# Transposes of 128-row slabs split into two 64-row halves that write two PSUM banks

### What is the reference?

```python
def _attn_ref(q, k, v, w_phi):                    # batch 4, heads 8, seq 576, head_dim 64, 128 features
    def phi(x):
        proj = np.einsum('bhsd,df->bhsf', x, w_phi)
        proj = proj - np.max(np.abs(proj), axis=-1, keepdims=True)
        return np.concatenate([np.exp(proj), np.exp(-proj)], axis=-1)
    q_p, k_p = (phi(q), phi(k))
    kv = np.einsum('bhsf,bhsd->bhfd', k_p, v)
    z = np.sum(k_p, axis=2)
    num = np.einsum('bhsf,bhfd->bhsd', q_p, kv)
    den = np.einsum('bhsf,bhf->bhs', q_p, z)[..., None] + 1e-06
    return num / den
# then x = heads side by side (4, 576, 512); gate = sigmoid(causal conv of x, 5 taps);
# y = (gate * (x @ w_val)) @ w_out; then each token goes to one of 8 experts: p[e] * (relu(y @ w1[e]) @ w2[e])
```

### What was edited?

Every transpose of a 128-row slab becomes two, of rows 0 to 63 and of rows 64 to 127. Each multiplies by a 64 x 64 part of the identity and writes 64 columns, the first half into bank 0 and the second into bank 1 of one two-bank tile `turn2`. So a bank now holds one half of every slab, and the reads out of PSUM take other views of it: `exp_q` reads one bank at a time, `exp_q_mixed` and `read_x` both. The eight q slabs are one group instead of two; the previous x, its mixed slab and the mixed q slab are another one instead of two. There are two counts of `turned` and `turn_read` a step instead of four. In front of each group (in `turn_q` and `turn_x`) stands an increment of a new semaphore `let_on`, which nobody waits for, behind the group's waits. ScalarE reads the x part before it takes the exponentials of the mixed q slab. The loops stay as they are.

```diff
--- before.py
+++ after.py
@@ -59,9 +59,10 @@
     SLABS = G + 1
     KVW = D + 1
     VW = MIX * KVW + 2 * KVW
-    TURNS = 4
+    TURNS = 2
     PROJ = 3
     HALO = TAPS - 1
+    QMIX = (FULL + 1) * HALF
     LG = 3
     LGW = 32
     SEG = S + HALO
@@ -214,7 +215,8 @@
 
     ctx = ExitStack()
     with ctx:
-        turn_ps = [ctx.enter_context(nc.psum_tensor(f"turn{i}", [P, 512], F32)) for i in range(2)]
+        turn2 = ctx.enter_context(nc.psum_tensor("turn2", [P, 2, 512], F32))
+        turn_ps = [turn2[:, i, :] for i in range(2)]
         pair_ps = ctx.enter_context(nc.psum_tensor("pair_ps", [P, 2, 512], F32))
         mix_ps = ctx.enter_context(nc.psum_tensor("mix_ps", [P, 512], F32))
         num_ps = ctx.enter_context(nc.psum_tensor("num_ps", [P, 2, 512], F32))
@@ -244,6 +246,7 @@
         num_ok = sem("num_ok")
         den_ok = sem("den_ok")
         normed = sem("normed")
+        let_on = sem("let_on")
         conv_step = sem("conv_step")
         woutt_in = sem("woutt_in")
         wog_made = sem("wog_made")
@@ -304,7 +307,7 @@
 
         def x_turned(n):
 
-            return TURNS * n + 7 if n + 1 < PAIRS else ALL_TURNS
+            return TURNS * n + 4 if n + 1 < PAIRS else ALL_TURNS
 
         CONSTS = 23
         LOOPS = 2
@@ -619,43 +622,38 @@
 
         @block.tensor
         def _(pe):
-            def number_of(n, j):
-
-                return n.times(TURNS, j - 1) if n.k or not isinstance(n.loop, int) else min(j, 2)
-
-            def bank_free(number):
-
-                if not (isinstance(number, int) and number < 2):
-                    pe.wait_ge(turn_read, number - 1)
-
-            def turn_q(n, j):
-
-                bank = turn_ps[j]
+            def banks_free(n, group):
+
+                if not (isinstance(n.loop, int) and n.k == 0 and group == 0):
+                    pe.wait_ge(turn_read, n.times(TURNS, group))
+
+            def turn_halves(src, at):
+
+                for h in range(2):
+                    rows = slice(h * HALF, (h + 1) * HALF)
+                    ins = nc.tensor.transpose(turn2[:, h, at:at + HALF], src[rows], ident[rows, rows])
+                return ins
+
+            def turn_q(n):
+
                 pe.wait_ge(shifted_ok, n.times(PROJ, 3))
-                bank_free(number_of(n, j))
-                for s in range(FULL):
-                    ins = nc.tensor.transpose(bank[:, s * P:(s + 1) * P], shifted[:, SLABS + 1 + j * FULL + s, :], ident[:])
+                banks_free(n, 0)
+                pe.sem_inc(let_on, 1)
+                for s in range(MIX):
+                    ins = turn_halves(shifted[:, SLABS + 1 + s, :], s * HALF)
                 ins.then_inc(turned, 1)
 
-            def turn_x(n, number, bank):
+            def turn_x(n):
 
                 pe.wait_ge(normed, n.times(1, 1))
-                bank_free(number)
-                for s in range(FULL):
-                    ins = nc.tensor.transpose(bank[:, s * P:(s + 1) * P], xo[:, s * P:(s + 1) * P], ident[:])
-                ins.then_inc(turned, 1)
-
-            def turn_x_mixed(bank):
-                return nc.tensor.transpose(bank[:, P:2 * P], xo[:, FULL * P:(FULL + 1) * P], ident[:])
-
-            def turn_mixed(n, first):
-
-                bank = turn_ps[1]
-                pe.wait_ge(turn_read, 2) if first else bank_free(number_of(n, 3))
-                ins = nc.tensor.transpose(bank[:, 0:P], shifted[:, SLABS + mixed_at(n), :], ident[:])
-                if not first:
-                    ins = turn_x_mixed(bank)
-                ins.then_inc(turned, 1)
+                pe.sem_inc(let_on, 1)
+                for s in range(FULL + 1):
+                    ins = turn_halves(xo[:, s * P:(s + 1) * P], s * HALF)
+                return ins
+
+            def turn_mixed(n):
+
+                return turn_halves(shifted[:, SLABS + mixed_at(n), :], QMIX)
 
             def product(dst, x, w, first, last):
 
@@ -715,12 +713,12 @@
 
             def numerators(n, first):
                 pe.wait_ge(kvz_ok, n.times(1, 1))
-                pe.wait_ge(turn_read, number_of(n, 1) + 1)
+                pe.wait_ge(turn_read, n.times(TURNS, 1))
                 if not first:
                     pe.wait_ge(normed, n.times(1))
                 for g in range(G):
                     if g == MIX:
-                        pe.wait_ge(turn_read, number_of(n, 3) + 1)
+                        pe.wait_ge(turn_read, n.times(TURNS, 2))
                     bank, at = (0, FULL) if g == MIX else (g // FULL, g % FULL)
                     for f in range(2):
                         for a in range(2):
@@ -735,17 +733,17 @@
                 first = isinstance(n.loop, int) and n.k == 0
                 if left >= 1:
                     project_k(n + 1)
-                for j in range(2):
-                    turn_q(n, j)
+                turn_q(n)
                 for f in range(2):
                     sum_kv(n, f)
                 if first:
                     make_wog()
                 if left >= 1:
                     project_q(n + 1)
+                banks_free(n, 1)
                 if not first:
-                    turn_x(n + (-1), number_of(n, 2), turn_ps[0])
-                turn_mixed(n, first)
+                    turn_x(n + (-1))
+                turn_mixed(n).then_inc(turned, 1)
                 if left >= 2:
                     project_mixed(n + 2)
                 if first:
@@ -807,9 +805,8 @@
                 for i in range(2 * CT):
                     val(b, i)
                     if b == 0 and i == 1:
-                        turn_x(Step(0, PAIRS - 1), ALL_TURNS - 2, turn_ps[0])
-                        bank_free(ALL_TURNS - 1)
-                        turn_x_mixed(turn_ps[1]).then_inc(turned, 1)
+                        banks_free(Step(0, PAIRS), 0)
+                        turn_x(Step(0, PAIRS - 1)).then_inc(turned, 1)
             pe.wait_ge(gated_ok, B * 2 * CT)
 
 
@@ -1003,14 +1000,17 @@
 
         @block.scalar
         def _(act):
-            def number_of(n, j):
-                return n.times(TURNS, j - 1) if n.k or not isinstance(n.loop, int) else min(j, 2)
-
-            def exp_q(n, j):
-                at, w = (j * FULL, FULL) if j < 2 else (MIX, 1)
+            def exp_q(n):
+                for h in range(2):
+                    for f, sign in ((0, 1.0), (1, -1.0)):
+                        ins = nc.scalar.activation(q_phi[:, f, 0:MIX, h * HALF:(h + 1) * HALF],
+                                                   turn2[:, h, :].rearrange("p (s x) -> p s x", x=HALF), ACT.Exp, scale=sign)
+                return ins
+
+            def exp_q_mixed(n):
                 for f, sign in ((0, 1.0), (1, -1.0)):
-                    ins = nc.scalar.activation(q_phi[:, f, at:at + w, :].rearrange("p s x -> p (s x)"),
-                                               turn_ps[min(j, 1)][:, 0:w * P], ACT.Exp, scale=sign)
+                    ins = nc.scalar.activation(q_phi[:, f, MIX, :].rearrange("p (h x) -> p h x", h=2),
+                                               turn2[:, :, QMIX:QMIX + HALF], ACT.Exp, scale=sign)
                 return ins
 
             def read_kv(n):
@@ -1024,12 +1024,13 @@
                 return x_t[rows, c, bass.ds(b, 1), HALO + at:HALO + at + w].rearrange("p b s -> p (b s)")
 
             def read_x(n):
-                return nc.scalar.copy(x_into(n, slice(0, P), 0, FULL * P), turn_ps[0][:, 0:FULL * P])
+                return nc.scalar.copy(x_into(n, slice(0, P), 0, FULL * P).rearrange("p (s h x) -> p h s x", h=2, x=HALF),
+                                      turn2[:, :, 0:FULL * HALF].rearrange("p h (s x) -> p h s x", x=HALF))
 
             def read_x_mixed(n):
                 for h in range(2):
                     rows = slice(h * HALF, (h + 1) * HALF)
-                    ins = nc.scalar.copy(x_into(n, rows, FULL * P, HALF), turn_ps[1][rows, P + h * HALF:P + (h + 1) * HALF])
+                    ins = nc.scalar.copy(x_into(n, rows, FULL * P, HALF), turn2[rows, h, FULL * HALF:(FULL + 1) * HALF])
                 return ins
 
             def exp_k(n):
@@ -1041,21 +1042,17 @@
 
             def step(n, last=False):
                 first = isinstance(n.loop, int) and n.k == 0
-                for j in range(2):
-                    act.wait_ge(turned, number_of(n, j) + 1)
-                    exp_q(n, j).then_inc(turn_read, 1)
+                act.wait_ge(turned, n.times(TURNS, 1))
+                exp_q(n).then_inc(turn_read, 1)
                 read_kv(n)
                 if first:
                     act.wait_ge(wog_made, 1)
                     nc.scalar.copy(wogt[:], num_ps[:, 0, 0:P]).then_inc(wog_ok, 1)
+                act.wait_ge(turned, n.times(TURNS, 2))
                 if not first:
-                    act.wait_ge(turned, number_of(n, 2) + 1)
-                    read_x(n + (-1)).then_inc(turn_read, 1)
-                act.wait_ge(turned, number_of(n, 3) + 1)
-                ins = exp_q(n, 2)
-                if not first:
```

(12 more changed lines are left out.)

### What did one profiled run look like?

How to read it: one execution, slowest core, us unless ns; L and a number is a source line. 1 busy time by engine, 2 the same in 40 slices (tenths; PEclk the granted TensorE clock), 3 DMA queues, 4 the chain that set the end, 5 groups by cost and what they waited for, 6 DMA issues and landing times. The chain is left out here.

```text
span 528.5 us, 13344 instructions
## 1 busy us (share of the span) xinstructions
PE 509.0 (96%) x5386; PEld 431.4 (82%) x5386; DVE 304.2 (58%) x492; ACT 262.1 (50%) x450; POOL 220.2 (42%) x224
## 2 busy tenths in 40 slices
PE   6998999999999999999998999999999999999993
PEld 5897999999999998678886777888887777888872
DVE  5686878889887654386515657522375568522231
ACT  3565676676785331553625556322555557422330
POOL 3079999999999950437610011001101102100001
PEclk9999999999999999999999999999999999999998
DMA  8465474655500000007579398211382876111101
GB/s 290 143 226 189 138 233 149 211 182 151 190 32 1 1 1 0 1 1 241 219 249 340 107 338 317 89 40 40 101 296 53 346 287 257 41 40 41 54 24 44
DMA packets 31351, 75.34 MB, mean 143 GB/s; under 512 B 4159, under 2 KB 4415, under 8 KB 31296
## 3 DMA queue, kind: packets, MB, share of 16 engines
q1 hardware_dynamic: 25600, 60.37, 33.9%
q0 software_dynamic: 3104, 9.46, 4.6%
q10 hardware_dynamic: 2592, 4.74, 3.1%
HBM read 57.46 MB, written 17.55 MB: 142 GB/s over the span
## 5 line engine op out<-in xcount | busy, mean ns | idle before, releaser
L568 POOL TENSOR_TENSOR gate<-gate,tap 128x576 f32<-128x576 f32 x64 | 93.2, 1456 | 5.3
L612 POOL DMA_INDIRECT out_rows<-o_sb,meta_cur x18 | 18.6, 1034 | 151.9 <-DVE o_sb L1450 151.9
L1437 DVE TENSOR_TENSOR h_t<-pair_ps,h_t 128x512 fp32r<-128x512 f32 x36 | 24.9, 690 | 88.4 <-ACT h_t L1177 88.4
L662 PE MATMUL turn<-wts,h_t 128*128 128x512 f32 x144 | 60.0, 417 | 0.7 <-issue 0.7
L662 PE MATMUL num_ps<-wts,y_t 128*128 128x512 f32 x144 | 59.5, 413 | 1.1 <-PEq L999 1.1
L663 PE MATMUL turn<-wts,h_t 128*128 128x512 f32 x144 | 57.0, 396 | 0.0
L663 PE MATMUL num_ps<-wts,y_t 128*128 128x512 f32 x144 | 56.9, 395 | 0.0
L664 PE MATMUL turn<-wts,h_t 128*128 128x512 f32 x144 | 56.8, 395 | 0.0
L664 PE MATMUL num_ps<-wts,y_t 128*128 128x512 f32 x144 | 56.8, 395 | 0.0
L1211 DVE TENSOR_REDUCE absmax<-pair_ps 128x8 f32<-128x1024 f32 x31 | 38.0, 1225 | 28.9 <-PE pair_ps L671 28.8
L1169 ACT ACTIVATE h_sb<-num_ps 128x512 f32<-128x512 f32 x36 | 21.6, 599 | 65.7 <-PE num_ps L664 65.7
(11 more groups left out here) (212 smaller groups left out, 1119.6 us busy)
## 6 DMA issues: line engine op xcount, KB each, us to landing
ring<-in_w SPq DMA_DIRECT2D x36, 512.0 KB, 7.1
stage<-in_w SPq DMA_DIRECT2D x28, 512.0 KB
kq_t<-in_kq SPq DMA_DIRECT2D x15, 576.0 KB, 6.2
sorted_rows<-padrow SPq DMA_DIRECT2D x9, 771.0 KB, 5.7
v_sb<-in_v_aug SPq DMA_DIRECT2D x16, 325.0 KB, 3.3
ysl<-sorted_rows ACTq DMA_DIRECT2D x18, 257.0 KB
wout_t<-in_w_out_t SPq DMA_DIRECT2D x1, 1024.0 KB, 8.7
wval_sb<-in_w_val SPq DMA_DIRECT2D x1, 1024.0 KB, 10.1
```

What stands on the lines that cost most here:

```text
L568: nc.gpsimd.tensor_tensor(g, g, tap[:, t % 2, :], ALU.add).then_inc(conv_step, 1)
L662: nc.tensor.matmul(dst, x[0], w[0], start=first, stop=False)
L1437: V.tensor_tensor(parts[1], proj_ps[half][:], parts[0].bitcast(F32), ALU.subtract).then_inc(ht_ok, 1)
```

### How fast was the old version?

| | before |
|---|---|
| device time, median of 3 | 529.83 us |
| span of the profiled execution | 528.5 us |
| PE (matmul) busy | 509.0 us, 96% |
| PEld (weight load) busy | 431.4 us, 82% |
| DVE busy | 304.2 us, 58% |
| ACT busy | 262.1 us, 50% |
| POOL busy | 220.2 us, 42% |

### Faster or slower?

Run time went up by 2.7%.

The changed kernel takes 545.3 us (median of six runs, 542.3 to 551.1) where the kernel before takes 530.2 us: a ratio of 1.027 (95% interval 1.0246 to 1.0294), slower by some 15 us. The run of 551.1 us was in a slower state, which some executions of a kernel show, and the ratio leaves it out. The profiled execution has a span of 545.4 us against 528.5 us.

What follows compares the result with a forecast made beforehand. The tensor engine was taken to set the pace of the attention steps, 9.16 us each. Cheaper transposes saved 4.7 us, increments and waits took back about 1 us: 3.7 us less, 526.1 us, range 520.5 to 532.5.

Steps and rivals of the forecast that it cites:

- what its transposes shed in one of the 16 steps the program sheds too, unless another engine takes over: Attention steps: the tensor engine sets the pace, 9.16 us a round without an idle stretch, so its savings shorten the kernel.
- The saving: Transposes, 14 slabs a step, about 224 in all: a pair of halves is 0.021 us cheaper than a slab, 4.7 us less.
- The strongest case against it: Transposes: both halves' weight loads run one after the other, 0.122 us a pair instead of 0.108; 4 us added, 534 us.
- The wait for the normalised rows: Turning of x: it waits for rows ending at 56.14 us and starts at 56.36, so q transposes can use only 0.2 us.
- The increments: Tensor engine's queue: 32 increments, with waits no longer riding on a transpose, guessed to cost about 1 us.

### Why was the prediction wrong?

It forecast 526.1 us, 3.7 us faster; the kernel took 545.3 us, some 15 us slower, and lies far outside the range.

**Main cause: TensorE ran out of instructions.** Idle time in which TensorE waited for nothing that the profile shows rose from 1.7 to 21.2 us before 175 us. In straight code these holes lie whole multiples of 256 of TensorE's records apart (a record is a weight load, a matmul, or a register or semaphore instruction), and each of those above 0.4 us ends 1.3 to 1.6 us behind a 16,384-byte transfer of code. The runs that kept the halves and changed the code's supply or its use show it. With TensorE's loop body cut from four steps to two, so that the repeats need no new code, the changed kernel took 529.8 us. With 14.8 us of useless matmuls added it took 2 us more only, and the holes shrank to 8.7 us. With 7.2 MB of padding stores moved away from most of the attention it took 538.7 us.

**The account.** Each operation's distance to the next is compared with the same distance in an undisturbed step. The holes cost 22.7 us where they cost 1.9 us before: 20.8 us more. The clock was at the lower of its two levels (1.2 instead of 2.4 GHz) in three stretches, 13.6 us together, each at or behind a hole of 2.4 us or more; the work in them took 5.6 us longer, a projection 1.97 us instead of 1.16. The turning of x came 0.4 to 0.6 us late in four steps, 1.9 us. Waits for a transfer and for ScalarE add some 2.5 us. Against it, the step's own work fell from 9.16 to 8.19 us: 0.42 us from the first of the eight q slabs to the sums of kv (1.02 became 0.60), 0.34 us from the turning of x to the mixed projection (0.80 became 0.46), and 0.1 us at each of two projections in front of transposes (1.09 became 0.99). That is about 15 us in all. 20.8 + 5.6 + 1.9 + 2.5 - 15 is 15.8 us; the attention got 16.2 us longer.

**The step that failed: "what its transposes shed in one of the 16 steps the program sheds too, unless another engine takes over".** It took for granted that TensorE's instructions are always there, and put missing code at nothing. The step did shed its 0.97 us, no other engine took over, and still 20.8 us of holes came on top. The kernel before gave two hints that were read past: 1.7 us of "issue" idle in the middle of the sums of kv, and the row of an instruction queue with 39 packets. With 410 records in 9.16 us a block of 256 lasts 5.7 us. In the changed kernel an undisturbed step has 429 records in 8.19 us, a block lasts 4.9 us, and that is where the holes open in straight code.

**The loop.** A third to a half of the loss is the loop's. With TensorE's loop written out the changed kernel took 540.7 us and had no hole of 6 us at the jump; with work added to the steps that hole stayed, 5.0 us long. Before, the second turn loaded no code at all; the body grew from about 1640 to 1743 records, and then it was loaded again. Whole slabs with 26 extra increments a step, so that the body was about as long as with the halves, had a hole of 3.0 us at the jump too, at a much slower pace, which speaks for the body's length. Where between the two lengths the limit lies, and what sets it, is open.

**The saving was put too low.** The sum gave 0.108 us to a whole slab and 0.087 us to a pair of halves, 0.021 us less, 4.7 us in all. The 0.108 us is the weight load's row. The matmuls of whole slabs took 1.02 / 8 = 0.128 us each, and those of a pair of halves 0.60 / 8 = 0.075 us; the weight loads of a pair took 0.079 us. With the shorter projections in front of them the work fell by about 15 us. The strongest case against it, that the weight loads of two halves follow one another and a pair takes 0.122 us, did not happen: the kernel got slower, but not for that reason.

**The wait for the normalised rows was right, and it binds.** The prediction gave 0.2 us a step as what the q transposes could use. With the two-step loop TensorE stood there 0.25 to 0.4 us in every step, and the step was 8.8 us instead of the 8.2 us of its work; with x turned behind the mixed projection that wait went and the step was 8.5 us.

**A cap that was missed.** Even with the code there, little could be had. GpSimd convolves the 16 pairs back to back at 9.6 us each, and later 10.0 to 11.6, longer than a step of 9.16 us, and the last batch of value products needs its end. With the two-step loop and x turned later the attention ended 5.6 us earlier than before; TensorE then waited 2.3 us for that end and ran 3.4 us at the lower clock, and the kernel took 530.2 us, as before the change. With the last convolution moved to VectorE on top it took 528.7 us (ratio to before 0.9954, 0.9919 to 0.999): the wait and the slow clock were gone, VectorE's extra operations cost about 1.5 us. The same move made the kernel before slower, 534.1 us, so there GpSimd did not hold TensorE. GpSimd's share, 9 in most slices of the attention, was on the page, and the prediction did not ask what it sets.

**The increments** were charged with about 1 us together with the waits. With three of them a step around whole slabs the kernel took 532.2 us, a ratio of 1.0011 (0.9988 to 1.0035); nothing contradicts the guess, and they are not what cost 15 us.

### What carries over to other kernels?

Before making small matmuls shorter or more numerous, work out how long the engine takes for 256 of its records, and look whether "issue" idle is already there. Here 5.7 us a block left one hole of 1.7 us, and at 4.9 us a block, with large transfers running, the code came too late again and again. A loop body that stays with the engine is worth more than it looks, and it can be tested by changing the body alone. And before a stage is shortened, look for an engine with a full share that runs behind it (here a convolution of 9.6 us a pair beside steps of 9.16 us): once the stage is shorter, its end may no longer be what the next one waits for.

### What did the hardware show that was not expected?

- Two half transposes in different rows of the array cost less than a whole one: 16 of them take 0.63 us of weight loads against 0.86 us for 8 whole ones, and 0.60 against 1.02 us until the next operation starts.
- A transfer of code takes about 1 us (at the jump 2.0), and TensorE goes on 1.3 to 1.6 us after its end. Holes of 2 to 3 us moved with large stores when these were moved.
- A loop body of about 1640 records of TensorE ran a second turn without loading code; one of 1743 records loaded it again.
- 26 increments in a row start 0.15 us apart and leave TensorE idle for 3 us; an increment behind a wait stood in the wait's own record, and three of these a step cost nothing measurable.
- In the changed kernel holes of 1.3 to 2.3 us left the clock as it was (1.32 us at 55.8 us, 2.26 us at 160.4 us). One of 2.4 us and one of 3.0 us were followed by 3.4 us at 1.2 GHz, and with one of 6.0 us the clock fell before the hole ended and stayed there for 6.8 us. The length alone does not decide: with the loop written out a hole of 1.83 us (to 117.4 us) was followed by 3.4 us at 1.2 GHz too, and with added work one of 1.69 us (to 100.6 us).
